# Centroid dots with the centroids stationary, in four column groups of TensorE

**Profile.** How to read it: one execution, slowest core, us unless ns; L and a number is a source line. 1 busy time by engine, 2 the same in 40 slices (tenths; PEclk the granted TensorE clock), 3 DMA queues, 4 the chain that set the end, 5 groups by cost and what they waited for, 6 DMA issues and landing times.

```text
span 812.1 us, 13405 instructions
## 1 busy us (share of the span) xinstructions
PE 788.2 (97%) x5341; PEld 729.2 (90%) x5341; DVE 387.5 (48%) x628; ACT 297.7 (37%) x448; POOL 161.6 (20%) x157
## 2 busy tenths in 40 slices
PE   7889999999999999999999999999999999999996
PEld 7779999999999999899999999978888888888885
DVE  5725455444544446875666665456350504232230
ACT  4243443343433532555555665444031201211011
POOL 1302212122131003370000000013041403232141
PEclk9999999999999999999999999999999999999999
DMA  6745656566575705676665665332001000000001
GB/s 134 160 98 130 146 113 151 111 145 141 124 211 109 209 28 169 242 215 201 198 202 210 229 231 198 114 125 85 0 1 46 7 1 1 26 27 1 0 14 39
DMA packets 76028, 93.13 MB, mean 115 GB/s; under 512 B 45968, under 2 KB 45968, under 8 KB 75984
## 3 DMA queue, kind: packets, MB, share of 16 engines
q1 hardware_dynamic: 73680, 86.20, 38.3%
q0 software_dynamic: 2304, 6.31, 2.1%
HBM read 59.31 MB, written 12.73 MB: 89 GB/s over the span
## 4 chain that ended last, share of the span: by engine, by line
PE 55%; DVE 2%; issue 1%; POOL 1%; ACT 1%; DMA 0%; POOLq 0%; ACTq 0%
PE psS L1381 5%; PE psS L1379 5%; PE psS L1380 5%; PE psS L1298 4%; PE psVD L1313 4%; PE psS L1297 4%; PE psS L1296 4%; PE psVD L1315 4%; PE psVD L1314 4%; PE psVD L1397 3%; PE psM L1397 3%; PE psM L1396 3%; PE psVD L1396 3%; PE psVD L1398 3%; PE psM L1398 3%
## 5 line engine op out<-in xcount | busy, mean ns | idle before, releaser
L659 PE MATMUL psVD<-Vp,PT 128*128 128x128 f32 x1152 | 150.1, 278 | 1.2 <-DVE neg_max L1001 1.2
L659 PEld LDWEIGHTS psVD<-Vp,PT 128*128 128x128 f32 x1152 | 145.9, 194 | 2.0 <-issue 1.5
L1791 POOL TENSOR_TENSOR g_lo<-gf,g_hi 128x512 fp32r<-128x512 f32 x48 | 62.1, 1293 | 316.1 <-ACT g_hi L1537 316.0
L1001 DVE TENSOR_REDUCE neg_max<-psM 128x1 f32<-128x768 f32 x90 | 86.1, 957 | 71.3 <-PE psM L633 71.3
L496 DVE TENSOR_TENSOR w_lo<-w_raw,w_hi 128x1024 fp32r<-128x1024 f32 x88 | 104.8, 1222 | 21.6 <-ACT w_hi L492 21.6
L1747 DVE TENSOR_SCALAR tmin<-psS,alpha_c 128x512 f32<-128x512 f32 x48 | 36.0, 751 | 151.0 <-PE psS L1381 150.9
L841 ACT ACTIVATE PT<-psS 128x768 f32<-128x768 f32 x96 | 76.1, 810 | 81.9 <-PE psS L651 81.9
L1537 ACT ACTIVATE g_hi<-gf 128x512 fp32r<-128x512 f32 x48 | 30.4, 633 | 164.8 <-DVE gf L1750 164.8
L492 ACT ACTIVATE w_hi<-w_raw 128x1024 fp32r<-128x1024 f32 x88 | 90.5, 1056 | 0.0
L1296 PE MATMUL psS<-xe_hi,w_hi 128*128 128x224 f32 x284 | 77.8, 274 | 1.8 <-DVE xe_lo L1661 1.8
L1297 PE MATMUL psS<-xe_lo,w_hi 128*128 128x224 f32 x284 | 77.9, 274 | 0.0
(11 more groups left out here) (258 smaller groups left out, 1456.8 us busy)
## 6 DMA issues: line engine op xcount, KB each, us to landing
w_raw<-in_moe_w SPq DMA_DIRECT2D x18, 2048.0 KB, 9.4
xs_slots<-zero SPq DMA_DIRECT2D x8, 784.0 KB
K<-Kh SPq DMA_DIRECT2D x32, 192.0 KB, 3.0
w_raw<-in_moe_w_in SPq DMA_DIRECT2D x2, 2048.0 KB, 8.3
w_raw<-in_moe_w_out SPq DMA_DIRECT2D x2, 2048.0 KB, 11.2
xe_n<-xs_slots SPq DMA_DIRECT2D x16, 224.0 KB, 8.7
Qn<-in_q SPq DMA_DIRECT2D x16, 192.0 KB, 5.0
Kn<-in_k SPq DMA_DIRECT2D x16, 192.0 KB, 4.0
```

Of the source, the lines that this page charges most:

```text
L659: mm = pe.matmul(psV[:, PVS * t:PVS * t + P], PT[par][:, c, t * P:(t + 1) * P], Vp[par][:, c, :], start=(c == 0), stop=(c == T - 1))
```

**Timings so far.**

| what | value |
|---|---|
| median of 3 runs | 815.73 us (813.92 to 816.78) |
| the profiled execution, its time and its span | 813.93 us, span 812.1 us |
| TensorE matmul busy | 788.2 us, 97% |
| VectorE, ScalarE, GpSimd busy | 387.5 (48%), 297.7 (37%), 161.6 us (20%) |
| mean granted TensorE clock | 0.992 of full speed |

**Computes.**

```python
# q, k, v: (2, 8, 768, 64); centroids: (8, 16, 64)
q_assign = np.argmax(np.einsum('bhsd,hcd->bhsc', q_n, c_n), axis=-1)   # q_n, k_n, c_n: normalised rows
k_assign = np.argmax(np.einsum('bhsd,hcd->bhsc', k_n, c_n), axis=-1)
mask = q_assign[:, :, :, None] == k_assign[:, :, None, :]
scores = np.where(mask, scale * np.matmul(q, k.transpose(0, 1, 3, 2)), -1e9)
attn = softmax(scores)
out = np.matmul(attn, v)      # then the two expert layers
```

**Patch.** For pairs 2 to 7 the dots leave the end of the odd slot. In the even slot ahead of the pair, four matmuls, each with the pair's 32 centroid columns stationary and 384 tokens moving, write 32 partitions each of `psD`; ScalarE copies `psD` to `dot_t`, and three transposes bring it back to tokens by centroids. GpSimd copies the pair's centroids to `cl_now` once a pair. The last step of the one-hots has four instructions instead of two, as the order of the tiles in `psD` is another.

```diff
+            def dots_across(j):
+                pe.wait_ge(s_clnow, j - 1)
+                pe.wait_ge(s_raw, 2 * j + 2)
+                for i in range(4):
+                    src = (QTr, KTr)[i // 2]
+                    h = i % 2
+                    mm = pe.matmul(psD[32 * i:32 * i + 32, 0:HALF], cl_now[:, :],
+                                   src[:, h * HALF:(h + 1) * HALF], start=True, stop=True)
+                mm.then_inc(s_dot, 1)
+
+            def transpose_dots(j):
+                pe.wait_ge(s_dotc, j - 1)
+                for t in range(T // 2):
+                    mm = pe.transpose(psD[:, t * P:(t + 1) * P], dot_t[:, t * P:(t + 1) * P], ident[:, :])
+                mm.then_inc(s_dott, 1)
...
                     score_tile(odd, t)
+                    if t == 0 and prev and nxt and not odd:
+                        dots_across(j + 1)
                     if t > 0 and after:
                         maximum(t - 1)
                     if t > 0 and prev and not second:
                         output(t - 1)
+                    if t == 1 and prev and nxt and not odd:
+                        transpose_dots(j + 1)
...
                     transpose_raw(Kn)
-                    dots(j + 2, (j + 2) % HP)
...
+            def copy_dots(j):
+                act.wait_ge(s_dot, j + 1)
+                nc.scalar.activation(dot_t[:, :], psD[:, 0:HALF], ACT.Copy).then_inc(s_dotc, 1)
+
+            def exps(g, par, dots_of=None):
                 for t in range(T):
+                    if dots_of is not None and t == 1:
+                        copy_dots(dots_of)
...
             def onehot_step(j, n, first):
                 if n == 0:
-                    dve.wait_ge(s_dot, j + 1)
+                    if first:
+                        dve.wait_ge(s_dot, j + 1)
+                    else:
+                        dve.wait_ge(s_dott, j - 1)
...
+                        for i in range(2):
+                            for half in range(2):
+                                best = dpri[:, :].rearrange("p (t i a h) -> p t i a h", t=T // 2, i=2, a=2)
+                                ins = nc.vector.tensor_tensor(
+                                    oh[:, T // 2 * half:T // 2 * (half + 1), 2 * i:2 * i + 2, 0:NCL],
+                                    cl_prio[:, 0:T, :].rearrange("p (t h) c -> p t h c", h=2),
+                                    best[:, :, i, half, :].unsqueeze(3).broadcast_to([P, T // 2, 2, NCL]),
+                                    ALU.is_equal)
...
                 if nxt2:
+                    pool.wait_ge(s_dot, j + 2)
+                    nc.gpsimd.tensor_copy(cl_now[:, :], cbd[:, (j + 2) % HP, 0:2 * NCL]).then_inc(s_clnow, 1)
                     lo_parts(j + 2, False)
```

More of the change, by code:

```diff
@@ L159, in program @@
         place[0] = max(y_end, attn_end)
+        dots_at = place[0]
+        dot_t = sb("dot_t", [P, HALF])
+        cl_now = sb("cl_now", [P, 2 * NCL])
+        place[0] = dots_at
         w_hi[0] = sb("w_hi0", [P, 8 * DM], F32R)
@@ L284, in program @@
         s_dot = sem("s_dot")
+        s_clnow = sem("s_clnow")
+        s_dotc = sem("s_dotc")
+        s_dott = sem("s_dott")
         s_ohc = sem("s_ohc")
@@ L835, in copy_row @@
                                      ACT.Copy).then_inc(s_row, 1)
-            def exps(g, par):
+            def copy_dots(j):
+                act.wait_ge(s_dot, j + 1)
+                nc.scalar.activation(dot_t[:, :], psD[:, 0:HALF], ACT.Copy).then_inc(s_dotc, 1)
+            def exps(g, par, dots_of=None):
                 for t in range(T):
+                    if dots_of is not None and t == 1:
+                        copy_dots(dots_of)
                     act.wait_ge(s_s, T * g + t + 1)
@@ L865, in body @@
                     act.wait_ge(s_pv, 2 * j - 1)
-                exps(2 * j, 0)
+                exps(2 * j, 0, j + 1 if prev and nxt else None)
                 if nxt:
@@ L961, in onehot_step @@
                     dve.wait_ge(s_ohc, 4 * j)
[L962 to L969, removed]
+                    dve.wait_ge(s_oht, j)
+                    oh = oh_n[:, :, :].rearrange("p t (s c) -> p t s c", s=4)
+                    if first:
+                        for i in range(2):
+                            ins = nc.vector.tensor_tensor(
+                                oh[:, :, 2 * i:2 * i + 2, 0:NCL],
+                                cl_prio[:, :, :].rearrange("p (t h) c -> p t h c", h=2),
+                                dpri[:, 12 * i:12 * i + 12].rearrange("p (t h) -> p t h", h=2).unsqueeze(3)
+                                .broadcast_to([P, T, 2, NCL]), ALU.is_equal)
+                    else:
+                        for i in range(2):
+                            for half in range(2):
+                                best = dpri[:, :].rearrange("p (t i a h) -> p t i a h", t=T // 2, i=2, a=2)
+                                ins = nc.vector.tensor_tensor(
+                                    oh[:, T // 2 * half:T // 2 * (half + 1), 2 * i:2 * i + 2, 0:NCL],
+                                    cl_prio[:, 0:T, :].rearrange("p (t h) c -> p t h c", h=2),
+                                    best[:, :, i, half, :].unsqueeze(3).broadcast_to([P, T // 2, 2, NCL]),
+                                    ALU.is_equal)
                     ins.then_inc(s_oneh, 1)
@@ L1029, in _ @@
             for n in range(5):
-                onehot_step(1, n, False)
+                onehot_step(1, n, True)
             hi_parts(1, False)
```

**After the run.** New time over old: 0.9918, so faster.

| what | value |
|---|---|
| this kernel, median of 6 runs | 810.06 us (808.14 to 811.58) |
| the kernel before, median of 6 runs beside it | 817.46 us |
| ratio | 0.9918, 95% interval 0.9890 to 0.9947 |
| the profiled execution, its time and its span | 810.97 us, span 808.6 us |

The change makes the kernel faster by 0.8%. On a median of 815.7 to 817.5 us that is 6.7 us, between 4.3 and 9.0.

The account below looks back on a forecast made before the run. TensorE was taken to bound the attention stage: 1.6 us of dots, 0.33 of transposes and 0.2 of shape changes make 2.1 us a pair against 2.6. Six pairs give back about 3 us: 812.8 us predicted, from 807 to 819.

Parts of the forecast that it names:

- TensorE is the bound: Attention stage: work leaving TensorE's queue shortens the stage if nothing makes it wait instead; removed dots take 2.60 us a pair.
- only neighbouring matmuls overlap: New dots, pairs 2 to 7: each matmul's two records share a group, so eight records take the time of five, 1.6 us.
- the gain forecast: Attention stage: a pair costs 2.1 us against 2.6, so six pairs give back about 3 us.
- Three transposes: Added on TensorE for each of pairs 2 to 7: six transposes take 0.65 us, so three take 0.33.
- Each change of the array's shape: TensorE around the new dots: 0.1 us for each change, an estimate; 0.2 us a pair in the sum.
- The rest hides: ScalarE's new copy falls into idle time beside the score tiles; with VectorE's longer one-hots, under 0.1 us a pair expected.
- waiting for one-hots: Before the one-hots' transposes: TensorE already waits 0.8 us in all for oh_n, and their last step now has four instructions.
- The other side: Attention stage: groups do not overlap, shape changes and later one-hots cost 0.3 us more; pairs lose 0.6 us each; slower 0.23.

**Why the prediction was right in its direction, and where its sum was off.**

The kernel became faster by 0.8% (ratio 0.9918), because the dots take 0.78 us a pair instead of 2.60: four matmuls, each with 32 centroid columns stationary, stream their tokens at once through four column groups of TensorE. The run that shows it kept everything else and only spread the same centroids among zeros over all 128 columns, so that the four matmuls followed one another: it took 1.80 us more a pair, 10.5 us more in all by the ratios, and ended 0.5% slower than the kernel before.

**TensorE is the bound, so what leaves its queue leaves the time.** Right. Moving the old dots to the new place and nothing else gave a ratio of 1.0001, so the place had no part in it, and against that kernel the trace gives the sum: the dots take 1.82 us less (0.78 instead of 2.60), the wait before them adds 0.36, the matmuls behind them 0.03, the transposes 0.33 and ScalarE's later copy of the one-hots 0.08. That leaves 1.02 us a pair, the gain measured.

**The dots would take 1.6 us, as only neighbouring matmuls overlap.** This step failed. It was assumed that the second record of a matmul, being in the same group as the first, holds up all matmuls behind it but the next. In the trace one record of each of the four matmuls starts within 0.04 us, and the second ones 0.35 us later: two waves, not five. With two groups of 64 columns there were four waves and 1.44 us, and with one group the whole 2.60 us came back. The forecast was 0.8 us a pair too high here, 4.9 us in all.

The Trainium skill, "TensorEngine Tiling (Array Packing)", Theoretical Speedup, gives up to 4 times for a small dimension of at most 32. By that rule the dots would take 0.65 us, an estimate (a quarter of 2.60); the trace shows 0.78, 3.3 times. With 0.65 in the sum the gain forecast would have been 8.5 us instead of 3, nearer to the 6.7 measured.

**Three transposes cost 0.33 us.** Right: the output step that holds them takes 0.92 us (131.32 to 132.24) instead of 0.59.

**Each change of the array's shape costs 0.1 us.** Right in size: with the dots one score tile later, where nothing is waited for, 0.10 us are lost ahead of them. At the other end it is about 0.15, an estimate: from the first dot to the second half of the next score tile it took 3.04 us with one group and 1.24 with four, 1.80 less, while three quarters of 2.60 are 1.95. Most of that stands in the 0.78 us already, so beside it the two changes add 0.13 us, 0.07 less than the 0.2 forecast. The Trainium skill, "TensorEngine Tiling (Array Packing)", Key Properties, says that a change of tiling mode drains the engine; the trace agrees in that something is lost at both changes, and no run shows whether it is a drain.

**The rest hides, to under 0.1 us a pair.** Wrong in one place. ScalarE's copy of the dots (0.49 us) ends before its transposes, and the one-hots' longer last step (four instructions, 0.76 us, against two and 0.61) ends 1.20 us before theirs: neither is waited for. TensorE's 0.8 us of waiting for one-hots, which the forecast named as a risk, is a single wait for pair 0, which the change does not touch. ScalarE's copy of the transposed one-hots starts 0.08 us later than before, about 0.5 us in all, for a reason that stays open; that is within the 0.1. But the new dots need all of `KTr` at once. ScalarE finishes it at 129.32 us, 0.3 us after TensorE could have begun, since the dots now come one score tile after the transposes that feed it. The old ones began with six that need `QTr` alone. This wait was not in the sum. It takes 0.36 us a pair; the run with the dots one score tile later took a pair down by 0.25 us, as the change of shape then shows its 0.10. Above the terms of the forecast the wait is thus 0.25 us a pair, 1.5 in all.

The gain forecast was 2.8 us before rounding. The dots add 4.9, the cheaper changes of shape 0.4; the wait takes 1.5, the later copy 0.5: 6.1 us, as in the trace, and 6.7 by the ratio. The gain was thus twice the forecast, and that the measured 810.06 us lies inside the forecast range is owed to the width of the range and in part to errors of opposite sign.

**The other side: 819.5 us if the groups do not overlap and the changes of shape and later one-hots cost 0.3 us more.** In all it was sized well: the kernel without groups measured 1.0047 of the kernel before, which is 3.8 us, and the forecast had 3.8 too (0.33 and 0.3 us a pair); the trace shows 0.78 us a pair (35.02 less 34.24), 4.7 in all. Its terms were others: 0.33 for the transposes was right, but the rest was the wait for `KTr` (0.36) and ScalarE's later copy (0.08), and no change of shape.

**What to carry to other kernels.**

Where a float32 matmul has few useful columns in what moves, make these columns stationary and give each of up to four such matmuls 32 output partitions of its own: they stream at once, even with two records each, and where TensorE is the bound, it pays as long as the transposes back, the changes of shape and new waits cost less than what is saved (here 0.8 against 1.8 us a pair). Put the block where all its operands have been ready for a while: these four matmuls started together, so they needed all their inputs at the start, and the copy that had been hidden behind the first half of the serial dots became a wait. To see whether a gain comes from packing or from the new place, spread the same stationary columns among zeros over the whole array; the result and the schedule stay, only the packing goes.

**What the runs showed of the hardware.**

- Four float32 matmuls of 384 columns took 0.78 us in four groups of 32 columns, 1.44 us in two groups of 64, and about 2.6 us with the whole array (eight records, one every 0.32 us). The groups ran side by side, in waves 0.32 to 0.38 us apart.
- Entering the shape with 32 columns cost 0.10 us (0.45 against 0.35 us from the last score matmul to the first dot), leaving it about 0.15, an estimate from 1.24 against 3.04 us.
- A wait at the entry covered that cost: with the wait for `KTr` the step from score to dots was 0.71 us, with the change of shape and without it.
- In the expert stage's gather TensorE idled 2.90 us, and from within that gap the granted clock stood at 0.50 for some 7 us; the matmuls of the late gather took 8.2 us instead of 5.3. In the profile of the kernel before it had idled 1.53 us there and the clock stayed at 1.00. With gaps of 2.06 and 2.07 us in two other kernels, the clock fell in one and stayed in the other.
